# Attention with two feed-forward stages: row factors stored to memory element by element instead of transposed on TensorE

## The diff under test

The row factors are stored to `r_dram` straight from `r_nat`, with the two axes of the destination exchanged, so that each of the 128x9 elements is written by itself. The transpose of `r_nat` on TensorE, its chunk R in the PSUM ring and the copy by ScalarE are gone. The store waits for `r_ready` (GpSimd) in place of `rounded[R]` (ScalarE), and GpSimd waits for the store of two pairs before, ahead of writing `r_nat` again. The ring is a chunk shorter, so the banks of the last pair's chunks are numbered anew, and the first chunk of the feed-forward stage waits for C2 where it waited for R.

```diff
--- before.py
+++ after.py
@@ -33,14 +33,14 @@
 NAT = 2 * QT * P + 2 * P
 
 
-G, C00, C01, C10, C11, C2, R, C3, PHI, TAIL = range(10)
-
-Q0 = 10
-RING = (G, Q0, C00, C01, C10, R, C11, C2, C3, PHI, TAIL)
-
-
-LAST_BANKS = {C00: 5, C01: 0, C10: 1, C11: 2, C2: 3, C3: 4, R: 3, PHI: 5, TAIL: 2}
-LAST_BEFORE = {C00: G, C3: Q0, R: C2, PHI: C00, TAIL: C11, Q0: C3}
+G, C00, C01, C10, C11, C2, C3, PHI, TAIL = range(9)
+
+Q0 = 9
+RING = (G, Q0, C00, C01, C10, C11, C2, C3, PHI, TAIL)
+
+
+LAST_BANKS = {C00: 4, C01: 0, C10: 1, C11: 2, C2: 3, C3: 5, PHI: 4, TAIL: 2}
+LAST_BEFORE = {C00: G, C3: Q0, PHI: C00, TAIL: C11, Q0: C3}
 
 CHUNK = 512
 TAIL_CHUNK = TOKENS % CHUNK
@@ -134,7 +134,6 @@
     phi_t_hi = sb("phi_t_hi", [S], F32R)
     phi_t_lo = sb("phi_t_lo", [S], F32R)
     r_rows = sb("r_rows", [2, S])
-    r_turned = sb("r_turned", [P])
     ident = sb("ident", [P])
     fill = sb("fill", [P])
     ident_b = sb("ident_b", [P], BF16)
@@ -296,8 +295,8 @@
             def spread_r(p):
                 if p >= 2:
                     sp.wait_ge(r_loaded[p % 2], 64 * (p // 2))
-                sp.wait_ge(rounded[R], p + 1)
-                sp.dma_start(r_dram[p % 2], r_turned[0:2 * FULL + 1, :]).then_inc(r_sent, 16)
+                sp.wait_ge(r_ready, p + 1)
+                sp.dma_start(r_dram[p % 2].rearrange("i q -> q i"), r_nat[:, p % 2, 0:2 * FULL + 1], allow_slow_non_contiguous=True).then_inc(r_sent, 16)
                 sp.wait_ge(r_sent, 16 * (p + 1))
                 if p >= 2:
                     sp.wait_ge(x_stored, p - 1)
@@ -404,6 +403,8 @@
                 pool.wait_ge(inv_done, p + 1)
                 if p == 0:
                     pool.wait_ge(gate_step, 9)
+                if p >= 2:
+                    pool.wait_ge(r_sent, 16 * (p - 1))
                 for a in range(2):
                     r = inv[:, u, 0:2 * FULL].rearrange("p (i a) -> p a i", a=2)[:, a]
                     rest = rest_by[:, m, 0:FULL, a]
@@ -498,8 +499,6 @@
                 before, q = RING[at], p if at >= 0 else p - 1
                 if before == Q0 and q >= 1:
                     pe.wait_ge(q0_summed, q)
-                elif before == R and q >= 0:
-                    pe.wait_ge(rounded[R], q + 1)
                 elif before != Q0 and q >= 0:
                     pe.wait_ge(low_done[before], q + 1)
 
@@ -527,9 +526,6 @@
                     if c == C3:
                         pad = prob[:, u, P_AT[LAST] + EDGE:P_AT[LAST] + KEYS]
                         mm = pe.transpose(ps[:, at + 2 * P:at + 3 * P], pad, ident[:, :])
-                elif c == R:
-                    pe.wait_ge(r_ready, p + 1)
-                    mm = pe.transpose(ps[0:2 * FULL + 1, at:at + P], r_nat[:, u, 0:2 * FULL + 1], ident[:, :])
                 elif c == PHI:
                     pe.wait_ge(phi_scaled, p + 1)
                     for i in range(FULL):
@@ -639,7 +635,6 @@
                     scores(g - 1, 2)
                 if is_pair(g - 2):
                     first_values(g - 2, 0)
-                    turn(g - 2, R)
                     first_values(g - 2, 1)
                     turn(g - 2, C11)
                     turn(g - 2, C2)
@@ -670,7 +665,6 @@
             turn(last, C3)
             first_values(last, 1)
             times_v(last, 1)
-            turn(last, R)
             turn(last, PHI)
             times_v(last, 2)
             turn(last, TAIL)
@@ -687,7 +681,7 @@
 
             for n in range(KF):
                 if n == 1:
-                    pe.wait_ge(rounded[R], PAIRS)
+                    pe.wait_ge(low_done[C2], PAIRS)
                 if EARLY <= n + 2 < KF:
                     hidden(0, n + 2, 0)
                 output(0, n, 0)
@@ -756,11 +750,6 @@
             def round_chunk(p, c):
                 at = ring_at(p, c)
                 act.wait_ge(turned[c], p + 1)
-                if c == R:
-                    if p >= 1:
-                        act.wait_ge(r_sent, 16 * p)
-                    act.activation(r_turned[0:2 * FULL + 1, :], ps[0:2 * FULL + 1, at:at + P], ACT.Copy).then_inc(rounded[R], 1)
-                    return
                 if c == G:
                     if p >= 1:
                         act.wait_ge(pv_done[LAST], p)
@@ -874,8 +863,6 @@
                     round_chunk(g - 3, C10)
                 if is_pair(g - 2):
                     exp_rows(g - 2, 3, 0)
-                if is_pair(g - 3):
-                    round_chunk(g - 3, R)
                 if is_pair(g - 2):
                     exp_rows(g - 2, 3, 1)
                 if is_pair(g - 3):
@@ -916,7 +903,6 @@
             act.wait_ge(scored[0], PAIRS)
             act.wait_ge(phi_done, PAIRS)
             x_round(0, 0)
-            round_chunk(last, R)
             round_chunk(last, PHI)
             round_chunk(last, TAIL)
```

## The program it belongs to

```python
def _attn_ref(q, k, v, M_prev, z_prev, beta):      # B, H, S, D = 4, 8, 576, 64, all float32
    scores = q @ k^T / sqrt(D), causal, minus the row maximum
    a = np.exp(scores)
    a /= a.sum(-1, keepdims=True) + 1e-09
    local = np.matmul(a, v)
    q_p = phi(q)                                    # elu(q) + 1
    mem_ret = np.einsum('bhsd,bhde->bhse', q_p, M_prev)
    mem_norm = np.einsum('bhsd,bhd->bhs', q_p, z_prev)[..., None] + 1e-06
    g = 1.0 / (1.0 + np.exp(-beta))[None, :, None, None]
    return g * mem_ret / mem_norm + (1 - g) * local

x = _attn_ref(...).transpose(0, 2, 1, 3).reshape(2304, 512)
x = elu(x @ w_in1) @ w_out1                         # 512 -> 2048 -> 512
return (h * clip(h + 3, 0, 6) / 6) @ w_out2         # h = x @ w_in2
```

## Where the time went without the edit

| what | value |
|---|---|
| measured time, median of 3 | 1031.43 us (1031.26 to 1031.65) |
| the profiled execution's own time | 1030.87 us |
| its span | 1029.1 us |
| TensorE matmul (PE) busy | 1010.4 us, 98% |
| TensorE weight load (PEld) busy | 820.4 us, 80% |
| VectorE (DVE) busy | 629.6 us, 61% |
| ScalarE (ACT) busy | 320.3 us, 31% |
| GpSimd (POOL) busy | 169.9 us, 17% |
| DMA moved | 49.49 MB in 22161 packets |
| median from issue to landing | nat 4.4 us, qk 4.1 us, r_rows 2.7 us |
| one pair, between two loads of nat (issued at 135.34 and 149.53 us) | 14.2 us |
| GpSimd idle before `m_split` (L376), on TensorE | 50.6 us, 14 times in 32 to 230 us |

### Profiler output for the unedited kernel

The page is one execution under the profiler, slowest core; times in us unless marked ns, Lnnn a source line. Parts: engine busy times, 40 slices in busy tenths (PEclk is TensorE's granted clock), DMA queues, the critical chain, the costliest instruction groups (busy, mean ns, idle before and its releaser), DMA issues.

```text
span 1029.1 us, 13986 instructions
## 1 busy us (share of the span) xinstructions
PE 1010.4 (98%) x5216; PEld 820.4 (80%) x5216; DVE 629.6 (61%) x1170; ACT 320.3 (31%) x744; POOL 169.9 (17%) x240
## 2 busy tenths in 40 slices
PE   5999999999999999999999999999999999999998
PEld 3776667778888888888998888888888888888897
DVE  4888888888664444443445566755655655565565
ACT  5999999994322011211212233001000100100000
POOL 5577877770000000000000000000000000000000
PEclk8999999999999999999999999999999999999999
DMA  5443344312330000000000132000000100100010
GB/s 185 125 154 127 133 147 141 117 55 65 111 99 4 1 1 1 0 0 0 1 1 1 62 103 82 21 1 15 27 0 0 41 0 0 41 0 0 0 42 21
DMA packets 22161, 49.49 MB, mean 48 GB/s; under 512 B 5200, under 2 KB 5344, under 8 KB 22112
## 3 DMA queue, kind: packets, MB, share of 16 engines
q1 hardware_dynamic: 21968, 48.84, 14.5%
q10 hardware_dynamic: 144, 0.00, 0.0%
HBM read 44.04 MB, written 4.79 MB: 47 GB/s over the span
## 4 chain that ended last, share of the span: by engine, by line
PE 86%; ACT 7%; DVE 5%; issue 1%; DMA 0%; POOL 0%; DVEq 0%; ACTq 0%
PE ps L595 38%; PE ps L609 19%; PE ps L617 19%; ACT prob L743 3%; PE ps L481 3%; DVE x_all L1048 2%; PE ps L520 2%; PE ps L551 1%; ACT x_low L749 1%; PE ps L526 1%; DVE pt_lo L1015 1%; DVE neg_max L1001 1%; PE ps L484 1%; ACT phi_exp L791 1%; DVE x_all L1055 1%
## 5 line engine op out<-in xcount | busy, mean ns | idle before, releaser
L595 PE MATMUL ps<-x_hi,w 128*128 128x512 f32 (+1 forms) x1280 | 362.8, 368 | 0.0
L595 PEld LDWEIGHTS ps<-x_hi,w 128*128 128x128 f32 x1280 | 232.8, 189 | 40.9
L595 PE MATMUL ps<-x_lo,w 128*128 128x512 f32 (+1 forms) x640 | 235.4, 368 | 0.0
L609 PE MATMUL ps<-h_hi,w 128*128 128x512 f32 (+1 forms) x640 | 181.2, 368 | 0.0
L617 PE MATMUL ps<-w,h_hi 128*128 128x512 f32 x576 | 177.8, 390 | 0.0
L595 PEld LDWEIGHTS ps<-x_lo,w 128*128 128x128 f32 x640 | 120.6, 188 | 20.1
L609 PEld LDWEIGHTS ps<-h_hi,w 128*128 128x128 f32 x640 | 116.0, 189 | 19.9
L1092 DVE CAST h_hi<-act_tmp 128x512 fp32r<-128x512 f32 (+1 forms) x160 | 64.0, 400 | 110.5 <-PE ps L609 58.6
L838 ACT ACTIVATE act_tmp<-ps 128x512 f32<-128x512 f32 (+1 forms) x80 | 44.4, 555 | 275.7 <-PE ps L595 275.6
L617 PEld LDWEIGHTS ps<-w,h_hi 128*128 128x128 f32 x576 | 107.2, 188 | 21.6
L609 PE MATMUL ps<-h_lo,w 128*128 128x512 f32 (+1 forms) x320 | 117.7, 368 | 0.0
(11 more groups left out here) (122 smaller groups left out, 1164.8 us busy)
## 6 DMA issues: line engine op xcount, KB each, us to landing
nat<-nat_in SPq DMA_DIRECT2D x16, 768.0 KB, 4.4
qk<-qk_t SPq DMA_DIRECT2D x15, 608.0 KB, 4.1
stage<-w_in SPq DMA_DIRECT2D x32, 256.0 KB, 2.7
stage<-w_out SPq DMA_DIRECT2D x32, 256.0 KB, 3.0
out<-rows_out SPq DMA_DIRECT2D x18, 256.0 KB, 2.1
r_rows<-r_dram SPq DMA_DIRECT2D x32, 128.0 KB, 2.7
r_rows<-r_dram SPq DMA_DIRECT2D x32, 16.0 KB, 2.7
qk<-qk_t SPq DMA_DIRECT2D x1, 352.0 KB, 5.0
```

Of the source, the lines that this page charges most:

```text
L595: mm = pe.matmul(ps[:, bank:bank + width], w[:, n, wp, 0, cols], xp[:, m, 0:width], start=(m == 0 and part == 0), stop=(m == KM - 1 and pa ...
L609: mm = pe.matmul(ps[:, Y_AT + 512 * m:Y_AT + 512 * m + width], w[:, n, wp, 1, cols], hp[:, n % 2, 0:width], start=(n == 0 and part == 0), ...
```

## Timing with the edit

Slower: a run takes 6.5% more time than it did.

The kernel after takes 1099.1 us (median, 1093.9 to 1101.9), the kernel before 1031.46 us: a ratio of 1.065, 95% interval 1.061 to 1.069, some 68 us slower. The forecast was 1027.6 us, in 1022.5 to 1032.0.

What follows compares the result with a forecast made beforehand. No single engine was taken to bound the attention stage, but a chain over ScalarE, VectorE and TensorE, about 14.2 us a pair. Saving about 0.25 us over 15 pairs, 3.8 us, with the store's delay hidden, gave 1027.6 us, range 1022.5 to 1032.0.

Steps and rivals of the forecast that it cites:

- the gain: Attention-stage chain: 0.11 us of transpose plus most of TensorE's 0.17 us wait, about 0.25 us a pair, 3.8 us in all.
- ScalarE's 0.6 us: ScalarE's idle 0.33 us and copy of 0.27 us a pair; beyond the counted gain, mostly caught by the next transposes.
- the shorter ring: PSUM ring: the looser order costs nothing, each chunk waiting for a bank freed earlier or at the same time.
- the price of the store: Store to r_dram: 1,152 single elements, 72 per engine, an estimated 3.2 us, landing some 3 us later than before.
- 44 ns a packet: DMA price for the store, from a stretch of small packets: 165 in 18.1% of 16 engines over 2.5 us.
- the place of the qk load in the queue: SyncE queue: qk issued near 147 instead of 144.17 us, about 1 us late for GpSimd in iterations that load weights.
- GpSimd's idle 3.6 us: GpSimd's wait for TensorE later in each iteration (50.6 us over 14), expected to hide the late qk.
- The forecast's slow case: Four-byte packets cost three times 44 ns: store 9.5 us, qk some 5 us late, about 2 us a pair, 1060 us.

Runs made afterwards that it cites:

- the 128-element run: Kernel after, but only column 0 of r_nat stored element by element, other rows filled once at the start and those factors left out of the output: 1045.36 us.

## Looking back

### Why the prediction was wrong

**The main cause.** The new store writes 1,152 elements of four bytes, and neighbours in memory lie four bytes apart. Such a store lands 9.7 to 15.2 us after its issue, where the store of nine contiguous rows took 1.2 us in most pairs, and from the end of its packets until it has landed the DMA engines hardly move anything else (10 packets in 3.3 us, where it is otherwise 166 in 2 us). With nine contiguous rows of a constant in its place, and everything else of the change kept, the kernel took 1028.2 us; with the same 1,152 elements written 64 B apart, into a tensor that nobody reads, 1028.3 us; with them dense, 1099.1 us. So the loss of 68 us is the dense single-element store and nothing else of the change. Why close neighbours make it slow stays open.

**What was right: the gain.** The forecast put the removed transpose and copy at 0.25 us a pair, 3.8 us in all. With a cheap store in place the kernel was 2.6 us faster (ratio 0.9975 of 1031.09 us, interval 0.9965 to 0.9984), and a pair took 14.0 us for 14.2. So the direction holds and the size was 1.2 us too high. The total fits the reading that most of ScalarE's 0.6 us is caught by the next wait, but its terms, the shorter ring among them, were not measured one by one.

**The step that failed: the price of the store.** The forecast took 44 ns a packet from a readback of 256 B and 2 KB packets, 72 packets to an engine, and came to 3.2 us, landing some 3 us later than before. As a price of packets this was not too low: written 64 B apart, the elements took 7.3 ns each, and the whole store landed in 2.7 us on an idle queue. But for dense elements the end of the packets isn't the end of the store. In one pair (store issued at 130.1 us) the last packet is recorded by 136 us and the store ends at 144.8 us, 8.7 us in which no packet runs. On an idle queue the same packets, 7.2 ns each, are over 2.3 us after the issue and the store ends after 9.7 us. The time goes neither with packets nor with bytes: 128 dense elements took 6.3 and 7.2 us on the idle queue, 512 took 8.9 and 11.5 us, 1,152 took 9.7 and 11.2 us. The packets from which the price was taken could not show it, since they read from memory and are far longer. An estimate from the 128-element run: about 5 us beyond the 1.2 us of a cheap store, over the 16 elements that share 64 B, would be some 0.3 us for each if they were written in turn. That they are written in turn is argued, not shown, and one such price does not fit all runs: by the same working, against the 2.7 us of the store 64 B apart, four elements to 64 B give 0.2 us each and the 1,152 dense ones 0.4 us.

The Trainium skill's page "DMA: Bandwidth & Descriptors", in its section Specifications, says that for transfers under 512 B the DMA engine does read-modify-write. By that rule alone all small packets should suffer; here only those with close neighbours did (9.7 us for 2.7 us 64 B apart), and the measurement decides. The Trainium skill's page "VectorE: DVE Perf Modes", in The three transpose paths, warns that a plain copy that transposes by strides is far slower than the transpose by the DMA hardware when the destination's innermost stride is large. That hardware transpose was not run here. This case agrees that such a store can be a trap, but the same transposition with larger strides was the fast one (2.7 us).

**The second step that failed: what a slow store does to others.** The forecast held the store's delay against one thing, the place of the qk load in the queue, and thought it hidden by GpSimd's idle 3.6 us. It was not hidden: between 32 and 290 us GpSimd waited 36.4 us for qk, up to 6.4 us at a time, and TensorE 20.4 us for what GpSimd computes next; in four of 13 pairs this wait is on the chain. The forecast's slow case had this way to TensorE; with a store of 9.5 us, close to the store's 9.7 us on an idle queue, it came to 1060 us, yet 39 us short. What it lacked is that other transfers are held up too; in five of the 13 pairs the chain goes over a load of nat. In the pair whose store was issued at 130.1 us, the longest of the run, the load of nat was issued 0.5 us ahead of the store, its packets were over by 136 us, and ScalarE got it at 142.6 us, 13.0 us after its issue; the median of all pairs was 8.3 us, for 4.4 us before. From there a loop closes over ScalarE, VectorE, TensorE and GpSimd to the next load of nat; the pair took 22.2 us. With the queue freed of its standstill, so that qk was issued while the store was still landing, qk took 10.5 us by the median for 4.7, in one pair it moved 10 packets in its first 3.3 us, and the kernel still took 1079.6 us. With the store on ScalarE's queue the loads on SyncE's queue were held just as well, and the kernel took 1136.0 us. With the store kept back until nat had landed, ScalarE's waits for nat fell to 2.6 us, but the queue stood still for nat and then for the store, and GpSimd's waits for qk rose to 69.5 us: 1129.1 us.

The Trainium skill's page "DMA: Bandwidth & Descriptors", in Queues, rings and completion order, says that a completion increments its semaphore only after every earlier write of that DMA engine, across its queues. No run here shows this rule by itself. Nat was issued ahead of the store, on the same queue, so the store's writes are no earlier ones, and yet nat was released 6.6 us after its packets were over; why is not shown. The loads issued behind a store lacked not their completion alone but their data, as the 10 packets in 3.3 us show.

**The clock adds to it.** In that longest pair TensorE's granted clock was full up to 138 us, 0.56 of full speed from 138 to 140 us and 0.50 from there to 151 us. Before it fell TensorE had been idle for 3.0 us, up to 137.7 us, behind GpSimd and its late qk; it was at the lower level already when it waited another 2.2 us, for nat, up to 144.6 us. From 144.6 to 148.7 us the granted clock is 0.50 of full speed, that is 1.2 GHz, over the 18 matmuls of the transpose of G, `times_m` and `first_rows`; the same 18 in the kernel before ran at full clock, 2.4 GHz. The windows of these stretches, first of the kernel after, then of the kernel before (stretch: its length, PE, PEld, DVE, ACT and POOL busy, granted clock, DMA share, GB/s):

```profile
144.60:148.70 4.10, 4.10 (x18) 3.23 (x19) 2.89 (x8) 2.87 (x10) 0.00 (x0) 0.50 0.23 74
```

```profile
130.03:132.27 2.24, 2.24 (x18) 1.62 (x16) 1.45 (x5) 2.22 (x7) 0.00 (x0) 1.00 0.62 241
```

4.10 us for 2.24 us: 1.9 us of this pair's extra 8.0 us are the lower clock, in a stretch that is on the chain. How much of the 68 us is due to the clock in all was not measured.

### What to carry to other kernels

Price a store by what its elements do at the memory, not by its packets: dense single-element writes landed 8 to 10 us late although their packets were short and soon over, and a price taken from reads or from longer runs says nothing of them. Such a store also held up the loads in flight near it here, on its own queue and on another, so look for the loop that a late load closes before calling a queue's delay hidden. Where a small tile has to be turned, turn it on chip: 32x32 blocks on VectorE cost 0.20 us a pair here and, with four stores of 128 B runs, made the kernel 0.2% faster than the transpose by TensorE with its copy.

### What the runs showed of the hardware that was not expected

- 1,152 single elements of 4 B to memory land in 2.7 to 2.9 us on an idle queue when neighbours are 32 or 64 B apart, in 3.3 to 3.5 us at 16 B, and in 8.1 to 11.2 us when dense (the last two pairs of three kernels). 128 dense elements still take 6.3 to 7.2 us.
- The trace records the packets of a dense store as short and early, and then shows nothing: for 8.7 us no packet ran while the store was unfinished. A DMA share near zero does not mean that the DMA engines are free.
- From the end of its packets until such a store has landed other loads, on the same queue or another, move almost nothing: 10 packets in 3.3 us on the same queue, 68 in 5.5 us with the store on another. A load whose packets were already over was released late too, by 6.6 us in one pair.
